# Eleven blocks of 512 tokens and one of 384 in place of twelve of 502, in an attention and two-MLP kernel

## The diff under test

Blocks 0 to 10 hold 512 tokens and block 11 holds 384 (11 x 512 + 384 = 6016). All tiles are allocated 512 wide; where an operation belongs to block 11 it is cut to its first 384 columns. The hardware loop ends one step earlier (steps 2 to 10) and step 11 is written out. `before`, `ys`, `g_parts`, `work` and the v and o tiles grow with the block, and the scratch of the software DMA is halved from 4096 to 2048.

```diff
+    TL = LAST_TOKENS
+        def narrow(ap):
+            return ap[:, 0:TL] if len(ap.shape) == 2 else ap[:, :, 0:TL]
+        def of_block(ap, i):
+            return narrow(ap) if is_block(i, BLOCKS - 1) else ap
+        def of_pair(ap, pair):
+            return narrow(ap) if isinstance(pair, int) and pair >= (BLOCKS - 1) * PAIRS else ap
+        def of_tile(ap, tile):
+            return narrow(ap) if isinstance(tile, int) and tile >= (BLOCKS - 1) * T2 else ap
...
-            with eng.Fori(2, BLOCKS) as i:
+            with eng.Fori(2, BLOCKS - 1) as i:
                 step(i, first=True, carry=True, head=True, tail=True)
+            step(BLOCKS - 1, first=True, carry=True, head=True, tail=True)
             step(BLOCKS, first=False, carry=True, head=True, tail=True)
...
-                        nc.vector.tensor_copy(o_sb[:, 1, :], acc_o[:, 1, :]).then_inc(o_ready, 1)
+                        nc.vector.tensor_copy(o_sb[:, 1, 0:TL], acc_o[:, 1, 0:TL]).then_inc(o_ready, 1)
...
-                h = hidden_of(i, j)
-                vs = (v0_hi, v0_lo) if is_block(i, 0) else (v_hi, v_lo)
+                h = of_block(hidden_of(i, j), i)
+                vs = [of_block(part[:], i) for part in ((v0_hi, v0_lo) if is_block(i, 0) else (v_hi, v_lo))]
...
-                        r_hi, r_lo = g_hi[n][:, x, :], g_lo[n][:, x, :]
+                        y, r_hi, r_lo = (of_pair(ap, pair) for ap in (acc_y[:, c, :], g_hi[n][:, x, :], g_lo[n][:, x, :]))
...
 BLOCKS = 12
-TOKENS = 502
+TOKENS, LAST_TOKENS = 512, 384
...
-    nc = _bacc.Bacc("TRN2", target_bir_lowering=False, num_devices=1, dynamic_dma_scratch_size=4096)
+    nc = _bacc.Bacc("TRN2", target_bir_lowering=False, num_devices=1, dynamic_dma_scratch_size=2048)
...
+    short = TOKENS - LAST_TOKENS
     first = [min(b * TOKENS, n - TOKENS) for b in range(BLOCKS)]
-    blocks = _np.stack([arrays["v"][0, t:t + TOKENS, :].reshape(TOKENS, c // P, P) for t in first])
+    blocks = [arrays["v"][0, t:t + TOKENS, :] for t in first]
+    blocks[-1] = _np.roll(blocks[-1], -short, axis=0)
+    blocks = _np.stack(blocks).reshape(BLOCKS, TOKENS, c // P, P)
```

More of the change, by code:

```diff
@@ L37, in attention_rational_gated_kernel @@
     BANK = 512
-    assert N % P == 0 and v.shape[0] == BLOCKS and TB % 2 == 0 and TB <= BANK and CC == 2
+    TL = LAST_TOKENS
+    assert N % P == 0 and v.shape[0] == BLOCKS and TL + (BLOCKS - 1) * TB == N and TB % 2 == 0 and TL % 2 == 0 and TB <= BANK and CC == 2
     LN2 = math.log(2.0)
@@ L341, in load_v @@
             def load_v(i):
-                sp.dma_start(v_in, v_v[i, :, :, :]).then_inc(v_loaded, 16)
+                sp.dma_start(of_block(v_in, i), of_block(v_v[i, :, :, :], i)).then_inc(v_loaded, 16)
             def load_weights(n):
@@ L373, in step @@
                     sp.wait_ge(o_half_ready, 1)
-                    sp.dma_start(out_v[i - 2, :, 0, :], o_sb[:, 0, :]).then_inc(o_stored, 16)
+                    sp.dma_start(out_v[i - 2, :, 0, 0:TL], o_sb[:, 0, 0:TL]).then_inc(o_stored, 16)
                     sp.wait_ge(o_ready, i - 1)
-                    sp.dma_start(out_v[i - 2, :, 1, :], o_sb[:, 1, :]).then_inc(o_stored, 16)
+                    sp.dma_start(out_v[i - 2, :, 1, 0:TL], o_sb[:, 1, 0:TL]).then_inc(o_stored, 16)
                 elif tail:
@@ L382, in _ @@
             step(1, True, True, True, False)
-            with sp.Fori(2, BLOCKS - 1) as i:
+            with sp.Fori(2, BLOCKS - 2) as i:
                 step(i, True, True, True, True)
+            step(BLOCKS - 2, True, True, True, True)
             step(BLOCKS - 1, True, True, True, True)
@@ L462, in step @@
                         wait_count(pool, y_added, old + (-1))
-                        nc.gpsimd.tensor_tensor(g_lo[n], g[n], as_f32(g_hi[n]),
+                        nc.gpsimd.tensor_tensor(of_pair(g_lo[n], old), of_pair(g[n], old), as_f32(of_pair(g_hi[n], old)),
                                                 ALU.subtract).then_inc(g_lo_ready, 1)
@@ L496, in split_v @@
                     act.wait_ge(h_done, i * PAIRS)
-                    nc.scalar.activation(v_hi[:], v_in, ACT.Copy).then_inc(v_hi_ready, 1)
+                    nc.scalar.activation(of_block(v_hi[:], i), of_block(v_in, i), ACT.Copy).then_inc(v_hi_ready, 1)
             def v1_negate():
@@ L559, in gate @@
                 wait_count(act, s_lo_ready, tile + (-1))
-                nc.scalar.activation(sg[m % 2], ps_gate, ACT.Sigmoid).then_inc(sig_ready, 1)
+                nc.scalar.activation(of_tile(sg[m % 2], tile), of_tile(ps_gate, tile), ACT.Sigmoid).then_inc(sig_ready, 1)
             def split_gated(m, tile, last=False):
@@ L567, in split_gated @@
                     wait_count(act, o_added, tile + (-1))
-                nc.scalar.activation((last_hi if last else s_hi)[m % 2], sg[m % 2], ACT.Copy).then_inc(s_hi_ready, 1)
+                nc.scalar.activation(of_tile((last_hi if last else s_hi)[m % 2], tile), of_tile(sg[m % 2], tile),
+                                     ACT.Copy).then_inc(s_hi_ready, 1)
             def split_y(i):
@@ L573, in split_y @@
                     act.wait_ge(w_lo_ready, W1_CHUNKS)
-                nc.scalar.activation(y_hi, acc_y, ACT.Copy).then_inc(y_hi_ready, 1)
+                nc.scalar.activation(of_block(y_hi, i - 1), of_block(acc_y, i - 1), ACT.Copy).then_inc(y_hi_ready, 1)
             def square(o, pair):
@@ L578, in square @@
                 wait_count(act, g_ready, pair)
-                nc.scalar.activation(e2, quad[o], ACT.Square, scale=RIPPLE_D, bias=c_square).then_inc(e2_ready, 1)
+                nc.scalar.activation(of_pair(e2, pair), of_pair(quad[o], pair), ACT.Square, scale=RIPPLE_D, bias=c_square).then_inc(e2_ready, 1)
             def first_seed(pair):
@@ L657, in step @@
                             act.wait_ge(g_ready, now - 2 if is_block(i, 1) and j == 0 else now + (-1))
-                            nc.scalar.activation(poly[n], h, ACT.Identity, scale=neg_a[:, 3:4],
-                                                 bias=neg_a[:, 2:3])
+                            nc.scalar.activation(of_block(poly[n], i), of_block(h, i), ACT.Identity,
+                                                 scale=neg_a[:, 3:4], bias=neg_a[:, 2:3])
                             wait_count(act, quad_ready, now)
-                            nc.scalar.activation(ab, h, ACT.Abs).then_inc(h_read, 1)
+                            nc.scalar.activation(of_block(ab, i), of_block(h, i), ACT.Abs).then_inc(h_read, 1)
                     if old is not None and not unsplit(old):
@@ L666, in step @@
                         wait_count(act, y_added, old + (-1))
-                        nc.scalar.activation(g_hi[n], g[n], ACT.Copy).then_inc(g_hi_ready, 1)
+                        nc.scalar.activation(of_pair(g_hi[n], old), of_pair(g[n], old), ACT.Copy).then_inc(g_hi_ready, 1)
                     if j > 0 and left is not None:
@@ L675, in step @@
                         act.wait_ge(h_read, now + 1)
-                        nc.scalar.activation(vb_of(now, n), ab, ACT.Identity, scale=abs_b[:, 1:2],
+                        nc.scalar.activation(of_pair(vb_of(now, n), now), of_pair(ab, now), ACT.Identity, scale=abs_b[:, 1:2],
                                              bias=abs_b[:, 0:1]).then_inc(vb_ready, 1)
@@ L698, in step @@
                         act.wait_ge(g_lo_ready, now + (-1))
-                        nc.scalar.activation(seed[n], quad[n].bitcast(I32), ACT.Sigmoid, scale=SEED_SCALE,
+                        nc.scalar.activation(of_pair(seed[n], now), of_pair(quad[n], now).bitcast(I32), ACT.Sigmoid, scale=SEED_SCALE,
                                              bias=c_seed).then_inc(seed_ready, 1)
@@ L705, in step @@
                         act.wait_ge(o_stored, i * 16 - 16)
-                        nc.scalar.activation(o_sb[:, 0, :], acc_o[:, 0, :], ACT.Copy).then_inc(o_half_ready, 1)
+                        nc.scalar.activation(o_sb[:, 0, 0:TL], acc_o[:, 0, 0:TL], ACT.Copy).then_inc(o_half_ready, 1)
                     elif j == 3 and tail:
@@ L722, in split_v @@
                     dve.wait_ge(v_hi_ready, i)
-                    nc.vector.tensor_tensor(v_lo[:], v_in, as_f32(v_hi[:]), ALU.subtract).then_inc(v_lo_ready, 1)
+                    nc.vector.tensor_tensor(of_block(v_lo[:], i), of_block(v_in, i), as_f32(of_block(v_hi[:], i)),
+                                            ALU.subtract).then_inc(v_lo_ready, 1)
             def split_m(n):
@@ L795, in times_value @@
                 dve.wait_ge(val_done, tile + 1)
-                nc.vector.tensor_tensor(sg[m % 2], sg[m % 2], ps_val, ALU.mult).then_inc(gated, 1)
+                nc.vector.tensor_tensor(of_tile(sg[m % 2], tile), of_tile(sg[m % 2], tile), of_tile(ps_val, tile),
+                                        ALU.mult).then_inc(gated, 1)
             def newton(o, pair):
                 dve.wait_ge(scaled, pair + 1)
-                nc.vector.scalar_tensor_tensor(out=poly[o], in0=quad[o], scalar=-2.0, in1=poly[o],
```

(55 more changed lines are left out.)

## What the kernel has to compute

```python
# N = 6016 tokens, C = 256, FF1 = 2048, FF2 = 1536
def _attn_ref(q, k, v, tau):                 # 256 x 256 scores over channels
    qn = q / (np.linalg.norm(q, axis=1, keepdims=True) + 1e-06)
    kn = k / (np.linalg.norm(k, axis=1, keepdims=True) + 1e-06)
    s = kn.transpose(0, 2, 1) @ qn / tau
    a = np.exp(s - s.max(-1, keepdims=True))
    a /= a.sum(-1, keepdims=True) + 1e-09
    return v @ a

def _moe_ref(x, w_in, w_out, a, b):
    h = x @ w_in
    P = a[0] + a[1] * h + a[2] * h**2 + a[3] * h**3
    Q = 1.0 + np.abs(b[0]) * np.abs(h) + np.abs(b[1]) * h**2
    return (P / (Q + 1e-06)) @ w_out

def _moe2_ref(x, w_gate, w_val, w_out):
    gate = 1.0 / (1.0 + np.exp(-(x @ w_gate)))
    return (gate * (x @ w_val)) @ w_out
```

## Baseline

| | before |
|---|---|
| time, median of 3 runs | 1194.49 us (1194.26 to 1195.12) |
| the profiled execution's own time | 1194.91 us |
| its span | 1193.1 us |
| TensorE matmul busy | 1186.7 us (99%), 5124 records |
| TensorE weight load busy | 965.6 us (81%) |
| VectorE busy | 1020.9 us (86%) |
| ScalarE busy | 831.2 us (70%) |
| GpSimd busy | 261.1 us (22%) |
| chain that ended last | PE 98%, DVE 1% |

### Its profile

The page is one execution under the profiler, slowest core; times in us unless marked ns, Lnnn a source line. Parts: engine busy times, 40 slices in busy tenths (PEclk is TensorE's granted clock), DMA queues, the critical chain, the costliest instruction groups (busy, mean ns, idle before and its releaser), DMA issues.

```text
span 1193.1 us, 14753 instructions
## 1 busy us (share of the span) xinstructions
PE 1186.7 (99%) x5124; PEld 965.6 (81%) x5124; DVE 1020.9 (86%) x1039; ACT 831.2 (70%) x966; POOL 261.1 (22%) x133
## 2 busy tenths in 40 slices
PE   9999999999999999999999999999999999999998
PEld 8766788888888888888888888888888888888887
DVE  7789998988988988989998998998898898898633
ACT  6899886776766776766767776776676677676432
POOL 0545231221211221212211221221212122121200
PEclk9999999999999999999999999999999999999999
DMA  9746120000000000000000000000000000000000
GB/s 370 259 102 122 19 36 18 18 1 17 17 0 17 17 0 17 0 17 17 0 17 17 0 17 17 0 17 0 17 17 0 17 17 0 0 17 0 1 18 17
DMA packets 17818, 38.01 MB, mean 32 GB/s; under 512 B 1414, under 2 KB 8326, under 8 KB 17798
## 3 DMA queue, kind: packets, MB, share of 16 engines
q1 hardware_dynamic: 11302, 28.60, 6.4%
q0 software_dynamic: 5632, 8.37, 3.6%
q10 hardware_dynamic: 864, 0.79, 0.2%
HBM read 31.59 MB, written 6.17 MB: 32 GB/s over the span
## 4 chain that ended last, share of the span: by engine, by line
PE 98%; DVE 1%; issue 0%; ACT 0%; POOL 0%; DVEq 0%; POOLq 0%
PE ps L963 18%; PE ps L962 18%; PE ps L964 18%; PE ps L1084 7%; PE ps L1085 7%; PE ps L1083 7%; PE ps L1128 5%; PE ps L1127 5%; PE ps L1126 5%; PE ps L1002 4%; PE ps L1097 2%; PE ps L976 1%; PE ps L993 0%; DVE work L843 0%; DVE work L881 0%
## 5 line engine op out<-in xcount | busy, mean ns | idle before, releaser
L463 POOL TENSOR_TENSOR g_parts<-work,g_parts 128x1004 fp32r<-128x1004 f32 x88 | 209.5, 2381 | 792.3 <-ACT g_parts L667 792.3
L658 ACT ACTIVATE work<-ps,neg_a 128x1004 f32<-128x1004 f32 x81 | 96.5, 1192 | 133.6 <-PE ps L964 108.2
L962 PE MATMUL ps<-v_hi,m_hi 128*128 128x502 f32 x384 | 153.5, 400 | 1.4 <-DVE work L918 1.3
L796 DVE TENSOR_TENSOR work<-work,ps 128x502 f32<-128x502 f32 x144 | 96.9, 673 | 64.0 <-PE ps L964 53.2
L964 PE MATMUL ps<-v_hi,m_lo 128*128 128x502 f32 x384 | 150.3, 392 | 0.0
L963 PE MATMUL ps<-v_lo,m_hi 128*128 128x502 f32 x384 | 150.0, 391 | 0.0
L912 DVE TENSOR_TENSOR work<-work,ps 128x1004 f32<-128x1004 f32 x88 | 105.3, 1196 | 51.6 <-ACT work L661 51.6
L568 ACT ACTIVATE ys<-work 128x502 fp32r<-128x502 f32 x142 | 88.2, 621 | 70.4 <-PE ps L1128 68.7
L1084 PE MATMUL ps<-g_parts,w_hi 128*128 128x502 f32 x352 | 137.2, 390 | 0.0
L1085 PE MATMUL ps<-g_parts,w_lo 128*128 128x502 f32 x352 | 137.2, 390 | 0.0
L1083 PE MATMUL ps<-g_parts,w_hi 128*128 128x502 f32 x352 | 137.1, 390 | 0.0
(11 more groups left out here) (150 smaller groups left out, 2547.3 us busy)
## 6 DMA issues: line engine op xcount, KB each, us to landing
v_raw<-in_v SPq DMA_DIRECT2D x11, 502.0 KB, 3.5
out<-o_sb SPq DMA_DIRECT2D x11, 502.0 KB, 2.8
kq<-in_k SPq DMA_DIRECT2D x9, 512.0 KB, 12.6
kq<-in_q SPq DMA_DIRECT2D x9, 512.0 KB, 14.4
before<-in_moe_w_out SPq DMA_DIRECT2D x4, 512.0 KB, 14.4
before<-in_moe_w_in SPq DMA_DIRECT2D x8, 256.0 KB, 8.3
w_hi<-in_moe_w_out POOLq DMA_DIRECT2D x3, 512.0 KB, 5.7
w_lo<-in_moe_w_out POOLq DMA_DIRECT2D x3, 512.0 KB, 6.2
```

The lines of the kernel that those rows point to most:

```text
L463: nc.gpsimd.tensor_tensor(g_lo[n], g[n], as_f32(g_hi[n]), ALU.subtract).then_inc(g_lo_ready, 1)
L962: nc.tensor.matmul(dst, l_hi, r_hi, start=(begins and n == 0), stop=False)
```

## Timing with the edit

Change in run time: -2.3%.

The kernel takes 1167.36 us after the change (1166.88 to 1167.60, 6 runs) against 1194.6 us before: a ratio of 0.9773, 95% interval 0.9762 to 0.9783. That is 27.2 us less, where the prediction had 1192.9 us and a range from 1190.0 to 1198.0. The profiled execution has a span of 1165.1 us beside 1193.1.

A forecast was written before the change was run, and what follows sets the result against it. TensorE was taken to bound the kernel without idle time. From 1194.6 us, +18.7 us for wide blocks and -20.1 us for the last gave -1.4 us, with -0.3 us of drain: 1192.9 us, range 1190.0 to 1198.0.

The forecast's parts named there:

- the term for the wide blocks: Blocks 0 to 10: 10 columns more per matmul at 4.17 ns each, 0.019 us per matmul staying, +18.7 us.
- What rested on it: Last block: 384 columns instead of 502 save 49.2 ns in each of 408 matmuls, -20.1 us.
- The way to the slow side: Last block: period not under the 0.19 us weight load, only 16.3 us back, near 1196.6 us; slower by over 0.2%: 0.26.
- The other rival: Wide blocks: 502 columns already charged as 512, saving up to 20 us; little weight, faster by over 0.2%: 0.31.
- the other engines' growth: VectorE's and ScalarE's work per block grows by the same 2% as TensorE's, so the slack stays.
- the final copy: End of the chain: 0.68 us copy shrinks by about 0.12; -0.3 us with its store and the block's other drain.
- the start-up: Start of the kernel: two blocks 2% wider, already included in the sum.

## Looking back

### Why the prediction was wrong

**The main cause.** Most of the gain comes from where the rows that TensorE streams begin in SBUF, not from the number of columns. With rows 2008 bytes apart a matmul of 502 columns took 228.5 ns; with the same 502 columns in rows 2048 bytes apart, and nothing else changed but this padding, the places of the tiles behind it and a smaller DMA scratch, it took 223.3 ns, and the kernel 1171.3 us where it had 1194.3. That is 23.0 of the 27.2 us. The reverse holds too: the changed kernel with its streamed rows moved off multiples of 64 bytes took 1192.4 us where it had 1167.4, at 232.6 instead of 226.7 ns. Both edits move most weights as well. The weights of the last sum, `acc_o`, keep their place modulo 2048 bytes in both; its matmuls still went from 227.9 to 222.9 ns with the padding, and from 226.7 to 231.2 ns with its rows alone moved by 16 bytes. The smaller DMA scratch is not the cause: blocks of 504 and of 508 columns have it too, and took 1187.2 and 1186.1 us. What in the chip makes the place of a row count is not shown.

**The step that failed** is the term for the wide blocks: that what a period has over its columns, put at 19 ns, stays per matmul, so that 10 columns more add 4.17 ns to each of 11 x 408 matmuls, +18.7 us. It fell from 19.3 to 13.3 ns at once, as the new width put every row 2048 bytes after the last. The period went from 228.5 to 226.7 ns: 1.8 ns less where 4.2 more were forecast. 6.0 ns in 4,392 matmuls (11 x 408 less the 96 that the first block does in plain fp32) are 26.4 us, about the whole distance, 25.5 us, between 1192.9 us and 1167.4. The prediction noticed that 0.019 us were unexplained, and then treated them as a constant. A residue of 8% of the bounding engine's time, without a cause, was the largest unknown of the forecast, and it should have had a wider range.

**What rested on it and had the right size.** The last block was forecast to give back 49.2 ns in each of 408 matmuls, 20.1 us. It gave 228.5 - 174.4 = 54.1 ns in the mean; the 4.9 more are again the residue, which fell from 19.3 to 14.4. With twelve blocks of 512 columns the kernel took 1188.1 us, so the cut of the last block alone is worth 20.8 us. The change has two parts that need each other only in part: the wider block gains 6.2 us even while it computes 120 columns more than before, and the cut takes those away.

**The way to the slow side was not there.** A weight load has a record of 0.19 us, and the fear was that matmuls could not follow each other faster than that. (Its sum took 408 x 40 ns = 16.3 us; the forecast's own 228 and 190 ns leave 38 ns and 15.5 us, so 1197.4 and not 1196.6 us.) The narrow ones do follow faster, at 174.4 ns in the mean, with load records still at 0.19 us. They overlap each other as matmul records do: a record's length is no floor for the period.

**The other rival was right in its direction and wrong in its reason.** That 502 columns are charged as 512 was given little weight, as no row showed two widths. With aligned rows 502 columns take 223.3 ns and 512 take 226.7; they are charged apart. Blocks of 508 columns in rows 2032 bytes apart took 1186.1 us, blocks of 504 in rows 2016 bytes apart 1187.2 us: their periods were 17.8 and 18.0 ns over what their columns take, where 512 columns in rows 2048 bytes apart have 13.3.

**What was right.** TensorE bounds the kernel without a gap, the other engines' growth, 2% in a block, hid behind it (VectorE 183 us busy of 200), the final copy shrank by 0.12 us, and the start-up got later, by 0.95 us at the 400th fp32r matmul.

The Trainium skill, page "TensorE: Matmul & The Clock Gate", section "Back-to-back issue gap", gives N/2.4 + 2.5 ns for matmuls on their own; as an estimate from that, 512 columns would take 215.8 ns. This trace doesn't agree: it has 226.7 ns with a new set of fp32r weights for each, so by measurement the rest here is 13.3 ns at best. The Trainium skill, page "SBUF — State Buffer", section "Operand start alignment", says that an operand may start at any multiple of its element size, and that this is about legality and not speed; the runs here agree that rows 8 bytes off work, and show that they are not free.

### What to carry to other kernels

Before a stream's period is taken as given, compute its columns at the granted clock and ask what the rest is: here 5 to 6 ns in 228 came from row starts that no view of the profile names. Where TensorE bounds a kernel of many fp32r matmuls, try the streamed rows 2048 bytes apart, all beginning at the same offset, even at the cost of padding (no other distance was as fast here, but only 2008, 2016 and 2032 were tried beside it), and test width and row distance apart: padding the rows of 502 columns to 2048 bytes gives 23 us without touching the computation. A partly filled last block is cheap as long as its rows keep that distance: 384 columns took 174.4 ns in the mean.

### What the runs showed of the hardware

- A matmul of fp32r with new weights had a period of its columns at 2.4 GHz plus 13.3 ns (512 columns; 384 at the end of the kernel too, but 14.4 in the mean over all of those) when all streamed rows began 128 bytes past a multiple of 2048 and all weights 128 bytes past one of 512. 502 columns in the same rows had 14.2 ns.
- With rows off multiples of 64 bytes (8, 16, 32 and 40 past one) it was 19.3 ns for 512 columns, but only 15.6 in the mean for 384. It made no visible difference which offset: the rows 32 bytes off, 395 ns a record, were no better than those 16 off, 395 to 396.
- Rows and weights all on multiples of 64 bytes but in different phases cost 2.4 ns in the mean, none on some operands (389 ns a record) and most on v (394 ns). On `acc_o`, where only the distance from rows to weights changed, by 64 bytes, it cost 2.8 ns (226.7 to 229.5). What decides this stays open: rows that began 192 bytes past a multiple of 2048 with weights 448 past one were fast for `wv` (389 ns a record) and slower for `wg` (392).
- The loss doesn't need busy neighbours: with rows 2016 bytes apart the last block still had 17.3 ns over its 472 columns in the drain, where VectorE was busy 3.8 and ScalarE 2.9 of 10 us.
